# Gated scan and two expert layers: expert blocks of four tiles in place of two, odd tails, weights split once per expert

### What does this kernel compute?

```python
# 1. gated scan: h = f*h + (1-f)*x along each sequence, f from a sigmoid
# 2. first expert layer: each token goes to one of 8 experts, greedily by descending
#    logit, at most cap = N // E = 1264 tokens per expert
for e in range(E):
    h = np.maximum(x[mask] @ w1[e], 0.0)      # 256 -> 1024
    out[mask] = h @ w2[e]                     # 1024 -> 256
# 3. second expert layer: each token to the expert of its largest logit, no cap
    out[mask] = gate_w[mask, None] * eom[mask, e, None] * (h @ w2[e])
```

### What does the change do?

`NB`, the tiles of a block, goes from 2 to 4. The 10 tiles of an expert in the first layer become blocks of 4, 4 and 2. In the second layer each expert has as many tiles as its count, rounded up to 128 (at least 2), in blocks of 4 and a tail of 3 or 2 (one tile left over becomes 3 + 2 in place of 4 + 1); each size has a body of its own. A hidden chunk streams up to 512 columns per matmul; `down` still streams 256 and now puts two tiles side by side in a PSUM bank. The four hidden banks stay four; rows, turned results, logits and ranks now share `wide_a`, and in the first layer TensorE waits for the placement steps (`place`) before it turns the next rows. All eight weight pieces of the next expert are split at the end of the first block of an expert (on both ScalarE and VectorE). Row, result and output buffers lie in buffers of the scan. The list of the second layer's rows is loaded in two parts, by ScalarE's queue.

```diff
-    NB = 2
-    EB1 = ceil_div(CAP, P * NB)
-    ET1 = EB1 * NB
+    NB = 4
+    ET1 = ceil_div(CAP, P)
+    SIZES1 = [NB] * (ET1 // NB) + [ET1 % NB] * (ET1 % NB > 0)
+    OFF1 = [sum(SIZES1[:i]) for i in range(len(SIZES1))]
+    assert min(SIZES1) >= 2
+    EB1 = len(SIZES1)
     NS1 = E * ET1
     BLOCKS1 = E * EB1
     TAIL = CAP - (ET1 - 1) * P
     BLOCKS2 = N // (P * NB) + E
-    LOOK1 = (BLOCKS1 + 2) * NB
-    LOOK2 = (BLOCKS2 + 2) * NB
+    LOOK1 = NS1 + 2 * NB
+    NBL = BLOCKS2 + 3
+    ZB = 2
...
-        hot_row = sb("hot_row", [P, 4, P])
-        hot_col = sb("hot_col", [P, 4, LOOK])
+        hot_row = flags_v[:, 0:4 * P].rearrange("p (i n) -> p i n", i=4)
+        hot_col = flags_v[:, 4 * P:4 * P + 4 * LOOK].rearrange("p (i n) -> p i n", i=4)
...
-        rows = sb("rows", [P, NB, D + PAY])
+        rows = y_tok[:].rearrange("p a t d -> p (a t d)")[:, 0:NB * (D + PAY)].rearrange("p (t d) -> p t d", t=NB)
...
-        h_ps = [bank[0], bank[1], bank[3], bank[7]]
-        t_ps = bank[2]
+        h_ps = bank[0:HB]
         z_ps = [bank[4], bank[5]]
-        zt_ps = g_ps = bank[6]
+        t_ps = wide_a
+        g_ps = wide_a[:, 0:512]
...
+        def tiles_of(e, pos):
+            return (e + pos // EB1) * ET1 + OFF1[pos % EB1], SIZES1[pos % EB1]
+        def before_of(e, pos):
+            n = SIZES1[pos - 1]
+            return e * ET1 + (OFF1[pos - 1] if pos else -n), n
+        def moe1_loop(eng, body, at_expert=None):
             with eng.Fori(0, E // 2) as pair:
                 for ws in range(2):
+                    e = pair * 2 + ws
+                    if at_expert:
+                        at_expert(e, ws)
+                    for pos in range(EB1):
+                        def earlier(todo):
+                            if pos == 0 and ws == 0:
+                                with eng.If(pair > 0):
+                                    todo()
+                                    eng.sem_inc(s_free, 1)
+                            else:
+                                todo()
+                        body(e * EB1 + pos, e, pos, ws, earlier)
+        def moe2_loop(eng, count, body, at_expert=None, pieces=None):
+            eng.reg_mov(count, 0)
+            with eng.Fori(0, E // 2) as pair:
+                for ws in range(2):
+                    e = pair * 2 + ws
+                    fours, threes, twos = [eng.value_load(bodies[0:1, i, bass.ds(e, 1)], min_val=0, max_val=NT)
+                                           for i in range(3)]
+                    if at_expert:
+                        at_expert(e + E, ws)
+                    def next_weights():
+                        if pieces and ws == 1:
                             with eng.If(pair < E // 2 - 1):
+                                pieces(e + E + 1, 1 - ws)
                                 eng.sem_inc(s_free, 1)
+                        elif pieces:
+                            pieces(e + E + 1, 1 - ws)
+                    def step(n, then):
+                        body(known(eng.snap(count), 0, BLOCKS2 - 1), n, ws, then)
+                        eng.reg_add(count, count, 1)
+                    with eng.If(fours > 0):
+                        with eng.Fori(0, known(fours, 1, NT)) as i:
+                            def once():
+                                if pieces:
+                                    with eng.If(i < 1):
+                                        next_weights()
                                         eng.sem_inc(s_free, 1)
+                            step(NB, once)
+                        eng.sem_inc(s_free, 1)
+                    with eng.If(threes > 0):
+                        step(3, lambda: None)
+                        eng.sem_inc(s_free, 1)
+                    with eng.If(twos > 0):
+                        step(2, lambda: None)
+                        eng.sem_inc(s_free, 1)
+                    if pieces:
+                        with eng.If(fours < 1):
+                            next_weights()
+                            eng.sem_inc(s_free, 1)
...
+            def gather(m, table, index, n, width, b):
 
                 if not isinstance(b, int) or b > 0:
                     apart(pool, m["turn"], b)
                     if m is m2:
                         apart(pool, m["pay"], b)
-                for s in range(NB):
-                    nc.gpsimd.tensor_copy(idx[:, s:s + 1], inv(b * NB + s, s)).then_inc(m["idx"], 1)
-                apart(pool, m["idx"], b * NB + NB)
-                for s in range(NB):
+                nc.gpsimd.tensor_copy(idx[:, 0:n], index).then_inc(m["idx"], 1)
+                apart(pool, m["idx"], b + 1)
+                for s in range(n):
...
+            def first(g, e, pos, ws, earlier):
+                t0, n = before_of(e, pos)
+                earlier(lambda: store_z(g, t0, n))
+                gather1(g + 2, e, pos + 2)
+
+                def out():
                     apart(pool, m1["store"], g * 16)
-                pool.sem_inc(s_stored, 1)
-                with pool.If(g > 0):
-                    list_z(g)
-                    apart(pool, m1["listed"], g * (16 * NB))
-                pool.sem_inc(s_listed, 1)
+                    pool.sem_inc(s_stored, 1)
+                    list_z(g, t0, n)
+                    apart(pool, m1["listed"], (t0 + n) * 16)
+                    pool.sem_inc(s_listed, 1)
+                earlier(out)
...
+                turned(m1, g + 1, tiles_of(e, pos + 1)[1])
+                if pos == 0:
+                    for i in range(PIECES):
+                        high_part(e + 1, 1 - ws, i)
...
-            def turn_rows(m, b):
-                pe.wait_ge(m["gather"], b * (16 * NB) + 16 * NB)
+            def turn_rows(m, b, n, gathered):
+                pe.wait_ge(m["gather"], gathered)
                 for h in range(DH):
-                    for s in range(NB):
+                    for s in range(n):
                         o = (h * NB + s) * P
                         last = nc.tensor.transpose(t_ps[:, o:o + P], rows[:, s, h * P:(h + 1) * P], ident[:])
                 last.then_inc(m["turn"], 1)
 
-            def hidden(m, g, ws, ks):
+            def hidden(m, g, ws, n, ks):
                 for k in ks:
 
                     pe.wait_ge(m["hev"], g * FC + (k + 1))
                     for h in range(DH):
-                        for n, (w, xs) in enumerate(((w_hi, x_hi), (w_hi, x_lo), (w_lo, x_hi))):
-                            last = nc.tensor.matmul(h_ps[k % HB][:, 0:NB * P], w1_of(w, ws, h, k), xs[:, h, :],
-                                                    start=(h == 0 and n == 0), stop=(h == DH - 1 and n == 2))
+                        for j, (w, xs) in enumerate(((w_hi, x_hi), (w_hi, x_lo), (w_lo, x_hi))):
+                            last = nc.tensor.matmul(h_ps[k % HB][:, 0:n * P], w1_of(w, ws, h, k), xs[:, h, 0:n * P],
+                                                    start=(h == 0 and j == 0), stop=(h == DH - 1 and j == 2))
                     last.then_inc(m["h"], 1)
 
-            def down(m, g, ws):
-                for s in range(NB):
-
-                    pe.wait_ge(m["zev"], g * NB + (s + 1))
-                    for k in range(FC):
-                        if s == 0:
-                            pe.wait_ge(m["hev"], g * FC + (k + 1 + HB))
-                        for n, (hs, w) in enumerate(((h_hi, w_hi), (h_hi, w_lo), (h_lo, w_hi))):
-                            last = nc.tensor.matmul(z_ps[s][:, 0:D], hs[:, k, s * P:(s + 1) * P], w2_of(w, ws, k),
-                                                    start=(k == 0 and n == 0), stop=(k == FC - 1 and n == 2))
-                    last.then_inc(m["z"], 1)
-
...
+            def first(g, e, pos, ws, earlier):
+                t0, n0 = before_of(e, pos)
+                t1, n1 = tiles_of(e, pos + 1)
+                n = SIZES1[pos]
+                hidden(m1, g, ws, n, range(0, 2))
+                earlier(lambda: turn_z(g, n0))
+                hidden(m1, g, ws, n, range(2, 4))
+                earlier(lambda: logits_z(g, n0))
+                hidden(m1, g, ws, n, range(4, 6))
+                earlier(lambda: places_z(g, n0))
+                hidden(m1, g, ws, n, range(6, FC))
+                earlier(lambda: pe.wait_ge(m1["place"], g * 2))
+                turn_rows(m1, g + 1, n1, (t1 + n1) * 16)
+                down(m1, g, ws, n)
...
+            def second(g, n, ws, then):
+                hidden(m2, g, ws, n, range(FC))
+                turn_rows(m2, g + 1, NB, g * (16 * NB) + 32 * NB)
+                down(m2, g, ws, n)
...
+            def low_parts(n, slot_):
+                for i in range(PIECES):
+                    low_part(n, slot_, i)
+            def first(g, e, pos, ws, earlier):
+                t0, n0 = before_of(e, pos)
+                n = SIZES1[pos]
+                hidden(m1, g, n, range(0, 2))
+                earlier(lambda: z_turned(g, n0))
+                hidden(m1, g, n, range(2, 4))
```

(219 more changed lines are left out.)

235 lines of the change are left out of this document (86 added, 149 removed).

### What did one profiled run look like?

The page is one execution under the profiler, slowest core; times in us unless marked ns, Lnnn a source line. Parts: engine busy times, 40 slices in busy tenths (PEclk is TensorE's granted clock), DMA queues, the critical chain, the costliest instruction groups (busy, mean ns, idle before and its releaser), DMA issues.

```text
span 1412.9 us, 35026 instructions
## 1 busy us (share of the span) xinstructions
PE 1252.1 (89%) x10329; PEld 1224.6 (87%) x10330; DVE 799.6 (57%) x2520; ACT 555.5 (39%) x1378; POOL 446.6 (32%) x603
## 2 busy tenths in 40 slices
PE   6895443979999999999999975899999999999996
PEld 6885432979999999999999975899999999999996
DVE  6997777946665656656666663443433444443332
ACT  3443221034344433444354322444444544454442
POOL 1003000024334343443433343343343444443333
PEclk9996565579999999999999997999999999999999
DMA  7993100002121212130313131213131132311111
GB/s 237 296 296 127 59 0 1 0 29 88 53 93 45 93 41 97 37 104 30 104 38 97 41 101 46 89 46 103 39 104 38 45 99 98 100 45 39 45 45 38
DMA packets 72307, 110.50 MB, mean 78 GB/s; under 512 B 10430, under 2 KB 57153, under 8 KB 72290
## 3 DMA queue, kind: packets, MB, share of 16 engines
q1 hardware_dynamic: 43090, 54.82, 11.6%
q0 software_dynamic: 18768, 45.12, 10.7%
q10 hardware_dynamic: 10432, 10.36, 2.3%
HBM read 78.34 MB, written 33.37 MB: 79 GB/s over the span
## 4 chain that ended last, share of the span: by engine, by line
PE 68%; DVE 14%; issue 9%; ACT 3%; DMA 2%; ACTq 1%; DVEq 1%; POOL 1%; POOLq 0%; SPq 0%
PE wide L947 27%; PE bank L935 23%; PE wide_a L935 6%; PE bank L912 2%; PE wide_a L964 2%; PE bank L926 2%; ACT w_hi L689 2%; DVE state L1082 2%; DVE feed L1069 1%; PE wide_a L957 1%; DVE x_in L1129 1%; DVE h_lo L1358 1%; DMA rows<-z_rows,idx 1%; ACT h_hi L702 1%; PE wide_a L813 1%
## 5 line engine op out<-in xcount | busy, mean ns | idle before, releaser
L1358 DVE SCALAR_TENSOR_TENSOR h_lo<-bank,h_hi 128x256 fp32r<-128x256 f32 x510 | 207.5, 423 | 426.7 <-ACT h_hi L702 416.1
L947 PE MATMUL wide<-w_hi,h_hi 128*128 128x256 f32 x1360 | 389.6, 286 | 12.9 <-DVE h_lo L1358 12.9
L947 PE MATMUL wide<-w_lo,h_hi 128*128 128x256 f32 x1360 | 378.3, 278 | 0.0
L947 PE MATMUL wide<-w_hi,h_lo 128*128 128x256 f32 x1360 | 378.2, 278 | 0.0
L935 PE MATMUL bank<-x_hi,w_hi 128*128 128x256 f32 x1020 | 295.1, 289 | 14.0 <-DVE w_lo L1433 5.9
L935 PE MATMUL bank<-x_hi,w_lo 128*128 128x256 f32 x1020 | 286.7, 281 | 0.0
L935 PE MATMUL bank<-x_lo,w_hi 128*128 128x256 f32 x1020 | 286.6, 281 | 0.0
L947 PEld LDWEIGHTS wide<-w_hi,h_hi 128*128 128x128 f32 x1360 | 255.7, 188 | 19.2 <-DVE h_lo L1358 19.1
L702 ACT ACTIVATE h_hi<-bank 128x256 fp32r<-128x256 f32 x510 | 190.1, 383 | 208.3 <-PE bank L935 190.1
L947 PEld LDWEIGHTS wide<-w_hi,h_lo 128*128 128x128 f32 x1360 | 256.6, 189 | 0.0
L947 PEld LDWEIGHTS wide<-w_lo,h_hi 128*128 128x128 f32 x1360 | 256.2, 188 | 0.0
(11 more groups left out here) (216 smaller groups left out, 2110.8 us busy)
## 6 DMA issues: line engine op xcount, KB each, us to landing
w_raw<-in_moe_w_dram SPq DMA_DIRECT2D x32, 1024.0 KB, 7.4
z_rows<-z POOLq DMA_DIRECT2D x40, 260.0 KB
f_in<-in_f_logit_dram SPq DMA_DIRECT2D x19, 512.0 KB, 5.3
x_in<-in_x_dram SPq DMA_DIRECT2D x19, 512.0 KB, 5.9
y_rows<-y_tok ACTq DMA_DIRECT2D x19, 512.0 KB, 3.8
rows<-z_rows,idx POOLq DMA_INDIRECT x94
out_dram<-o_rows,token_id POOLq DMA_INDIRECT x90, 2.5
rows<-y_rows,idx POOLq DMA_INDIRECT x84
```

The source lines that it names most:

```text
L947: last = nc.tensor.matmul(z_ps[s][:, 0:D], hs[:, k, s * P:(s + 1) * P], w2_of(w, ws, k), start=(k == 0 and n == 0), stop=(k == FC - 1 and ...
L1358: v.scalar_tensor_tensor(out=h_lo[:, k, :], in0=h_ps[k % HB][:, 0:NB * P], scalar=0.0, in1=h_hi[:, k, :].bitcast(F32), op0=ALU.max, op1=AL ...
```

### What were the times without the change?

| | us or share |
|---|---|
| median of three runs | 1410.73 |
| profiled execution, its own time | 1414.84 |
| span of its trace | 1412.9 |
| TensorE matmul busy, whole span | 1252.1 (89%) |
| VectorE, ScalarE, GpSimd busy | 799.6, 555.5, 446.6 |
| TensorE busy, 400 to 880 us (first expert layer) | 447.61 of 480, granted clock 0.98 |
| TensorE busy, 920 to 1400 us (second expert layer) | 474.32 of 480, granted clock 1.00 |
| VectorE busy in the same two stretches | 291.72 and 195.38 |

### Did it help?

The edit cost 4.3% of the run time.

The changed kernel takes 1469.9 us (four runs, 1468.8 to 1472.42) against 1409.7 us before, a ratio of 1.0431 with a 95% interval of 1.0411 to 1.0451: 60 us slower, where 1377 us was forecast. The profiled execution spans 1467.7 us.

The account below looks back on a forecast made before the run. TensorE was taken to bound both expert layers (busy 93% of the first, 99% of the second). The sum was 1410.7 - 34 - 12 + 10 + 4 = 1379 us; forecast 1377 us, 1354 to 1400 in 8 cases of 10.

Parts of the forecast that it names:

- the first layer was to come out 10 us worse: First expert layer: gains and losses at block ends, with 24 blocks after the change, leave the layer 10 us worse.
- The wait itself: First layer's block ends: TensorE waits for VectorE's rank steps before turning rows, 1 to 2 us each, 24 to 48 us.
- waits for h_lo: First layer before the change: TensorE waits 0.48 us behind VectorE's weight and rank steps, up to 19 us over 40 blocks.
- 12 us from streaming 512 columns: First product, both layers: saves the fixed part of half the matmuls, some 0.3 us per four tiles, 12 us.
- fixed part: Per-matmul cost within 114 ns, not separable there; estimated at 5 to 10 ns.
- fewer padded tiles: Second layer: rounding to 128 saves four to eight tiles, likeliest six, at 5.67 us each: 34 us, between 23 and 45.
- the switch between bodies: Strongest way to slower: with serial rank steps, over 4 us in each of 24 first-layer blocks, about 1425 us; slower 0.08.
- the ends: Four gathers instead of two ahead of either layer's first block, and more count steps between them, add about 4 us.
- eviction and splitting hide: First layer: apart from block ends, both stay hidden, as each chunk takes TensorE twice as long and four banks remain.

### Why was the prediction wrong?

**Main cause.** The change made TensorE wait, in 23 of the 24 blocks of the first expert layer, for VectorE's chain of rank steps (a token's place in its second expert) before it could turn the next rows, because both now use the same accumulator banks. The trace shows 44.1 us of that wait, and a granted clock of 0.50 or 0.51 behind 7 of the 23. With the ranks moved to a free bank and the wait put later, and nothing else changed, the kernel took 1407.6 us instead of 1469.9, and the first layer 543.4 us instead of 602.2. That is level with the kernel before (ratio 0.9979) and not faster; where the rest of the forecast gain went is told below.

**Where the forecast failed: the first layer was to come out 10 us worse, and came out 56.6 us worse.** The wait itself was sized well (1 to 2 us in 24 blocks, 24 to 48 us; measured 44.1, 1.9 each). Two things around it were not.
- What would pay for it was too large. To come from 24 to 48 us down to 10, the forecast counted up to 19 us of waits for h_lo (VectorE's part of a hidden chunk) and did not work out the rest. The h_lo waits were 12.9 us and did vanish. But 5.7 us of waits without a releaser, with half clock behind them, and 2.8 us of waits for VectorE's choice of the second expert came in their place: with the rank wait taken away the layer is only 2.2 us shorter than before (543.4 against 545.6).
- A wait was priced as idle time alone. It also costs the clock: 58.8 us came back for 44.1 us of wait, and of the 14.7 us between them some 10 are work at the lower of the two levels, 1.2 GHz (mean granted clock of the layer 0.97 with the waits, 0.99 without). In one two-tile block the 48 matmuls behind the wait took 7.19 us at first and 5.68 us without it.

The Trainium skill, "TensorE: Matmul & The Clock Gate", section "Part 1: The HAM clock gate", states that TensorE's clock has two states, 1.2 and 2.4 GHz, set by how busy it has been. The trace agrees with the two levels: 0.50 or 0.51 behind 7 of the 23 waits, 1.00 behind the other 16.

**Wrong: 12 us from streaming 512 columns.** A matmul of 512 columns takes 233 ns, two of 256 took 227 to 236 ns. The forecast took a fixed part of 5 to 10 ns per matmul, a guess that no run shows: a block of four tiles takes 23.43 us, two blocks of two took 22.7 to 23.5. The Trainium skill, "TensorE: Matmul & The Clock Gate", section "Back-to-back issue gap", gives a single matmul a gap of about 2.5 ns beyond its columns; no run here shows it.

**Right in kind, then lost: fewer padded tiles.** The second layer computes 83 tiles instead of 90, seven fewer, where likeliest six were forecast for 34 us. But the layer gained only 11.2 us. When all its blocks ran through the four-tile body alone, and the bodies for three and two tiles were left out, a tile cost 5.88 us (one run) and TensorE had no wait without a releaser in that layer; with the three bodies a tile cost 6.34 us, and the layer had 27.0 us of such waits and half clock behind the longest. So some 38 us went to the separate bodies, a term that the sum had put at nothing. The forecast named the switch between bodies only in its sentence on how the time could end slower, at over 4 us in each first-layer block together with the rank steps (1425 us). By its own sum, 96 us for 24 blocks in place of the wait's middle, 36, would have come to about 1439.

The DMA queue for instructions fits: 75 packets after, 7 before, 50 when only the first layer of the kernel before was written out, which cost 6 us (1416.99 us, ratio 1.0049). In the second layer it moved 34 packets with the three bodies and 3 with the four-tile body alone. The Trainium skill, "Runtime: NRT & Kernel Launch", section "Instruction fetch mechanics", states that instructions are prefetched in sequence, and that a taken branch out of what is held stalls until its target is fetched. The runs agree in kind, with waits of 2.4 to 2.8 us at the jumps back of the written-out kernel. In the changed kernel's second layer a packet of instructions ends 0.6, 1.0 and 1.4 us before TensorE goes on after its three longest waits; that the fetch ends these waits is inferred from packets and places, not shown.

**Too low, but of little weight: the ends.** The start, the change of layers and the end cost 9.4 us more (3.3 + 2.8 + 3.3), where 4 were forecast; the last 3.3 us behind the last matmul were not in the forecast.

**Right: eviction and splitting hide.** Of TensorE's waits in the first layer none over 3 us in total is for them, and the wait for w_lo (the low part of split weights), 5.9 us before, is gone.

### What carries over to other kernels?

Before two uses share a PSUM bank to make room, ask who reads the older one last: a chain of eight tiny vector instructions is nothing until the fastest engine must wait for its end. Price a wait of TensorE by what stands behind it too, and look for a bank that is free while the value lives; here moving it gave 62 us. A body of its own for each tail size saves work in the tiles and can spend it again, here some 38 us, in waits that go with loading its instructions: count it against the padding that it saves. Padding every tail to four tiles was no way out here (1509.04 us against 1469.9); fewer sizes were not tried.

### What did the hardware show that I had not expected?

- The clock behind equal waits differs: behind waits of 2.27 to 2.37 us the 48 matmuls of a two-tile block took from 5.67 to 7.20 us, so one block's trace does not tell what the next will lose.
- Waits at jumps back do not follow the number of instruction packets: in the changed kernel 1.7 to 2.4 us in layer 1, which loads 38 packets, and 4.85, 6.66 and 7.43 us in layer 2, which loads 34. What sets their length stays open.
- At granted clock 1.00, the kernel before runs its 256-column matmuls at 113.4 ns in some blocks and 117.9 in others; the changed kernel's second product ran at 118 ns wherever the clock was full. Neither the waits nor the loading of code explains it (the written-out kernel still shows both paces, and the four-tile body alone, with few packets, shows 118). This stays open.
